# Storing y block by block, loading the third stage's weight slots later, and spreading its operand fills over two steps

## What was changed

y is stored in four blocks of 384 KB instead of one transfer of 1,536 KB, and the semaphore counts go from 16 to 64 for each y. Two blocks go in products 5 and 6 of the same step, two in products 0 and 1 of the next. Slots 0, 1 and 2 are loaded in products 2, 4 and 6 of step 41, slots 3 to 7 in slots 0, 3, 6, 9 and 12 of step 42 (before: 0 to 4 in products 2 to 6, and 5, 6, 7 in slots 1, 6, 11). Slot 2 is split in slots 4 and 5 of step 42 and not in 0 and 2. The third stage's fills for the next group get places of their own.

```diff
     def filled_at(f, slot):
-        at_slot = SECOND_FILL if f == 1 else {4: 0, 11: 1, 12: 2, 15: 3, 16: 4, 19: 5, 22: 6} if f < 6 else {3: 0, 5: 1, 7: 2, 9: 3, 11: 4, 13: 5, 15: 6}
+        at_slot = SECOND_FILL if f == 1 else {4: 0, 11: 1, 12: 2, 15: 3, 16: 4, 19: 5, 22: 6} if f < 6 else {3: 0, 5: 1, 7: 2, 9: 3, 11: 4, 13: 5, 15: 6} if f < 12 else {3: 0, 5: 1, 12: 2, 15: 3, 16: 4, 20: 5, 22: 6}
+    def rest_filled_at(f, slot):
+        return {4: 0, 6: 1, 13: 2, 16: 3, 18: 4, 20: 5, 23: 6}.get(slot) if f >= 12 else None
...
-                (1, 2): ((42, 0), (42, 2)), (1, 3): ((42, 7), (42, 9)), (1, 4): ((42, 9), (42, 12)), (1, 5): ((43, 7), (43, 9)),
+                (1, 2): ((42, 4), (42, 5)), (1, 3): ((42, 7), (42, 9)), (1, 4): ((42, 9), (42, 12)), (1, 5): ((43, 7), (43, 9)),
...
-                sp.wait_ge(y_stored[s % 2], 16 * (s // 2 + 1))
+                sp.wait_ge(y_stored[s % 2], 64 * (s // 2 + 1))
...
-        def store_y(s):
-            sp.wait_ge(comb, comb_no(B0 + s, K11, 1))
-            sp.wait_ge(c21_copied, 2 * s + 2)
-            sp.dma_start(y_dram[s], ob[:, s % 2]).then_inc(y_stored[s % 2], 16)
+        def store_y(s, i):
+            if i == O21:
+                sp.wait_ge(c21_copied, 2 * s + 2)
+            else:
+                sp.wait_ge(comb, comb_no(B0 + s, {O12: K12, O22: K22, O11: K11}[i], 1))
+            sp.dma_start(y_dram[s, :, i], ob[:, s % 2, i]).then_inc(y_stored[s % 2], 16)
...
-                if s > 0 and o == 1:
-                    store_y(s - 1)
+                if o in (5, 6):
+                    store_y(s, (O12, O22)[o - 5])
+                if s > 0 and o in (0, 1):
+                    store_y(s - 1, (O11, O21)[o])
...
-                if m == C0 and slot == 2:
-                    store_y(NSB - 1)
+                if m == C0 and slot in (1, 2):
+                    store_y(NSB - 1, (O11, O21)[slot - 1])
...
# vector
-                if j == 3 and s < NSB - 1 and filled_at(f, slot) is not None:
-                    fill_lo(f, filled_at(f, slot))
-                if j == 0 and s > 0 and filled_at(f - 1, slot + 14) is not None:
-                    fill_lo(f - 1, filled_at(f - 1, slot + 14))
+                if j == 3 and s < NSB - 1 and rest_filled_at(f, slot) is not None:
+                    fill_lo(f, rest_filled_at(f, slot))
+                if j == 0 and s > 0 and rest_filled_at(f - 1, slot + 14) is not None:
+                    fill_lo(f - 1, rest_filled_at(f - 1, slot + 14))
...
# gpsimd
-            if s == NSB - 1 and o in (2, 3, 4, 5, 6):
+            if s == NSB - 1 and o in (2, 4, 6):
                 pool.wait_ge(prod, prod_no(C0 - 1, o - 1, 1))
-                load_slot(o - 2)
+                load_slot(o // 2 - 1)
...
-                if m == C0 and slot in (1, 6, 11):
-                    if slot == 1:
-                        pool.wait_ge(prod, prod_no(C0 - 1, 6, 1))
-                    load_slot(5 + slot // 5)
+                if m == C0 and slot in (0, 3, 6, 9, 12):
+                    pool.wait_ge(prod, prod_no(m, slot // 2, 0) if slot > 0 else prod_no(C0 - 1, 6, 1))
+                    load_slot(3 + slot // 3)
```

More of the change, by code:

```diff
@@ L1269, in snap_down @@
                 if s >= 2:
-                    act.wait_ge(y_stored[s % 2], 16 * (s // 2))
+                    act.wait_ge(y_stored[s % 2], 64 * (s // 2))
                 elif s == 0 and st == 0:
@@ L1314, in snap_c @@
             if m < C0 + 2 and which == S1 and st == 0:
-                act.wait_ge(y_stored[m % 2], 16 * (NSB // 2))
+                act.wait_ge(y_stored[m % 2], 64 * (NSB // 2))
             if m >= C0 + 2 and which == S1:
```

## What the kernel has to compute

```python
x = attention(q, k, v)                     # (4608, 512), softmax in chunks of 64
xn = x / sqrt(mean(x * x) + 1e-6) * rms_g
g = xn @ w_gate
y = (g / (1 + exp(-g)) * (xn @ w_val)) @ moe_w_out
h = y @ moe2_w_in
out = (h * clip(h + 3.0, 0.0, 6.0) / 6.0) @ moe2_w_out
```

## Baseline

| | |
|---|---|
| time, median of 3 runs | 1632.48 us (1631.77 to 1633.53) |
| profiled execution, its own time | 1638.92 us |
| its span in the trace | 1637.1 us |
| granted clock of TensorE, mean | 0.997 |
| TensorE busy | 1601.3 us, 98% |
| DVE, ACT, Pool busy | 64%, 52%, 48% |
| TensorE's waits between 860 and 960 us | one, 2.5 us, for DVE's `hl_b` |
| TensorE's waits between 960 and 1240 us | 0.9 us, three, for DVE's `ub` |
| landing of `hl_b` loads, median over the kernel | 5.8 us |

### One profiled run, no edit

One profiled execution on the slowest core, in us unless ns is written; L12 is line 12 of the kernel. 1 busy time (PEld: TensorE's weight loads), 2 busy tenths in 40 slices (PEclk: granted clock), 3 DMA queues, 4 the chain that ended last, 5 costly groups with the idle time before them and its releaser, 6 DMA issues.

```text
span 1637.1 us, 29677 instructions
## 1 busy us (share of the span) xinstructions
PE 1601.3 (98%) x11308; PEld 1567.7 (96%) x11310; DVE 1041.6 (64%) x1433; ACT 859.0 (52%) x1341; POOL 789.3 (48%) x779
## 2 busy tenths in 40 slices
PE   7799999999999999999999999999999999999999
PEld 5688999999999999999999999999999999999999
DVE  5877877868655554854454776665666775455454
ACT  5676776655544444544444565554655644434432
POOL 2753544457866664432320387687576630231231
PEclk9999999999999999999999999999999999999999
DMA  9786877545465556989997756657558986776674
GB/s 176 175 192 162 202 175 185 165 129 181 152 238 189 207 198 233 349 307 325 325 318 273 258 202 236 231 181 253 203 184 279 369 278 202 225 225 206 211 229 135
DMA packets 336190, 366.88 MB, mean 224 GB/s; under 512 B 187312, under 2 KB 299696, under 8 KB 332848
## 3 DMA queue, kind: packets, MB, share of 16 engines
q1 hardware_dynamic: 319744, 334.16, 64.7%
q0 software_dynamic: 8800, 28.85, 5.1%
q10 hardware_dynamic: 7504, 1.97, 0.8%
HBM read 200.80 MB, written 164.10 MB: 223 GB/s over the span
## 4 chain that ended last, share of the span: by engine, by line
PE 83%; DMA 4%; SPq 3%; ACT 3%; issue 3%; DVE 2%; POOL 2%; ACTq 0%; DVEq 0%; POOLq 0%
PE bx L1008 14%; PE by L1008 13%; PE bx L1010 13%; PE bx L1009 13%; PE by L1010 13%; PE by L1009 13%; DMA hl_b<-h_scratch 2%; SPq L595 1%; PE att L977 1%; PE att L986 1%; PE att L933 1%; DMA hl_d<-u_scratch 1%; DVE tx L1558 1%; PE att L956 1%; SPq L602 1%
## 5 line engine op out<-in xcount | busy, mean ns | idle before, releaser
L1008 PE MATMUL bx<-tx,wr 128*128 128x384 f32 x840 | 285.7, 340 | 9.4 <-DVE tx L1558 5.6
L1008 PE MATMUL by<-tx,wr 128*128 128x384 f32 x840 | 285.9, 340 | 2.0 <-DVE wr L1572 1.2
L1010 PE MATMUL by<-tx,wr 128*128 128x384 f32 x840 | 281.3, 335 | 0.0
L1009 PE MATMUL by<-tx,wr 128*128 128x384 f32 x840 | 281.2, 335 | 0.0
L1010 PE MATMUL bx<-tx,wr 128*128 128x384 f32 x840 | 281.2, 335 | 0.0
L1009 PE MATMUL bx<-tx,wr 128*128 128x384 f32 x840 | 281.2, 335 | 0.0
L1610 DVE TENSOR_TENSOR hl_d<-hl_d 128x1536 fp32r<-128x1536 f32 x84 | 146.5, 1779 | 91.8 <-ACT hl_d L1304 91.7
L1931 POOL DMA_DIRECT2D out_dram<-ot x128 | 70.2, 557 | 248.3 <-DVE ot L1633 245.8
L1610 DVE TENSOR_TENSOR hl_b<-hl_b 128x1152 fp32r<-128x1152 f32 x84 | 118.9, 1429 | 109.2 <-ACT hl_b L1304 108.5
L1304 ACT ACTIVATE hl_d<-hl_d 128x1536 fp32r<-128x1536 f32 x84 | 123.3, 1486 | 113.0 <-DMA hl_d<-u_scratch 113.0
L1008 PEld LDWEIGHTS bx<-tx,wr 128*128 128x128 f32 x840 | 157.9, 188 | 15.0 <-DVE tx L1558 8.0
(11 more groups left out here) (206 smaller groups left out, 3758.1 us busy)
## 6 DMA issues: line engine op xcount, KB each, us to landing
hl_d<-u_scratch SPq DMA_DIRECT2D x84, 768.0 KB, 4.5
hl_b<-h_scratch SPq DMA_DIRECT2D x84, 576.0 KB, 5.8
u_scratch<-ut SPq DMA_DIRECT2D x48, 576.0 KB, 3.7
h_scratch<-ht SPq DMA_DIRECT2D x36, 576.0 KB, 3.5
u_scratch<-ub SPq DMA_DIRECT2D x96, 192.0 KB, 3.2
u_scratch<-ub SPq DMA_DIRECT2D x48, 384.0 KB, 2.5
h_scratch<-vb SPq DMA_DIRECT2D x72, 192.0 KB, 3.1
h_scratch<-vb SPq DMA_DIRECT2D x36, 384.0 KB, 3.0
```

Source lines behind the costliest of these rows:

```text
L1008: pe.matmul(dst, w_hi, m_hi, start=start, stop=False, skip_group_check=not opens)
L1009: pe.matmul(dst, w_hi, m_lo, start=False, stop=False, skip_group_check=not opens)
L1010: return pe.matmul(dst, w_lo, m_hi, start=False, stop=stop, skip_group_check=not opens)
```

## Forecast, written ahead of the run

TensorE, busy for 98% of the span, was taken to bound the kernel, so only what starves it counts. Sum: 1632.5 - 4.3 + 0.7 + 0.9 - 0.2 = 1629.6 us, range 1625.5 to 1635.

## Timing with the edit

The edit cost 0.92% of the run time.

The changed kernel takes 1649.59 us (median, 1647.14 to 1650.87) against 1633.01 us before: ratio 1.0092, interval 1.0071 to 1.0113. It is slower, not the 3 us faster that was forecast. The profiled executions have spans of 1645.3 us and 1637.1 us.

A forecast was written before the change was run, and what follows sets the result against it.

The forecast's parts named there:

- The spread fills find hardly a wait to remove: Later in the third stage, where TensorE waits 0.9 us in all, the spread fills were to save 0.2 us.
- The 4.3 us are removed: Second stage, product between the Pool requests of slots 2 and 3: its loss to waiting and lower clock goes, 4.3 us.
- The two new waits: Seventh product's operand halves 0.7 us late behind slot 1's splitting; third stage's first step, last product's combination 0.9 us later.
- The strongest way to the other side: Slots 1 and 3 land in 9.4 us, each holding TensorE 3 to 4 us, clock falls: about 1638 us; slower given 0.16.

## Review

### Why the prediction was wrong

**The main cause.** The change made the kernel 16.6 us slower at the median because the last of the seven fills of each group of four steps moved from slot 1 to slot 9 of the group's first step. SyncE asks for the next y (1,536 KB) only when all seven fills are done with the old one, and it works in program order. So the request went out 13.4 us and not 6.4 us after the step began (by ACT's first relu), and the stores of the operands behind it 13.7 and not 8.6 us. Behind the load these stores took 8.2 us to land; with the load cut to 4 KB, 2.9. ACT could not copy into their buffers and TensorE waited 10.3 us in all, with some more lost at the lower clock. Three runs show it: with the new fills alone the kernel took 1648.4 us (1631.7 before); with no fill moved and only the request made as late, 1657.5 us (1634.9 before); with everything changed but the request cut to 4 KB, 1632.9 us, equal to the kernel before (ratio 0.999, 0.9977 to 1.0003).

**"The spread fills find hardly a wait to remove; I count 0.2 us" was the step that failed.** It is true that there was little to gain: 0.9 us of waits in the stretch. The step counted only what the fills could bring, not what waited for the last of them. The late request added 14.9 us to four steps, where the term had -0.2. The rows for it were at hand: the next y was requested 6.4 us into the step, its followers landed 1.4 us before ACT needed them, and the request's condition counts all seven fills. Stores issued 5.1 us later could not fit in 1.4 us. Apart from the request the term was nearly right. With the late request cut to 4 KB, the 23 steps from the third stage's first relu to its last took 337.6 us with the new fills; with the fills in their old places and the rest of the change they took 338.4, one trace each.

**"The 4.3 us are removed" was mostly one execution's accident.** The forecast took a gap of 10.57 us between two Pool requests, against 6.24, from the one profiled execution of the kernel before, which at 1638.92 us was itself 6 us above the median. Two traces of kernels with the same second stage (the new fills alone, and the late request alone) show that product at 6.25 us and the worst one at 6.61 and 6.90 us: 0.4 to 0.7 us is what there was in them. Much of the crowding was that execution's too: in the same two traces the halves of `hl_b` landed in 7.0 and 7.5 us, not 11.4, and the slots in 9.2 and 9.9. The change did relieve it, to 5.8 us for the halves and 7.1 for the slots, and that was worth nearly nothing.

**The two new waits, 0.7 us for the seventh product's operands behind the splitting of slot 1 and 0.9 us for slot 3, requested late behind Pool's sums, came with about the right sum, but not with these sizes.** From Pool's request for the last slot ahead of its sums to the third stage's first relu the changed kernel takes 936.63 - 915.00 = 21.63 us, the kernel with the fills alone 936.71 - 916.93 = 19.78: 1.85 us more, against 1.6 forecast. The last matmul on `hl_b` starts 922.17 - 915.00 = 7.17 us after the request, with the fills alone 922.54 - 916.93 = 5.61: so the seventh product lost 1.6 us, more than twice the 0.7. TensorE waited 0.8 and 0.2 us for its two halves and lost the rest around these waits. Only 0.3 us are left for the third stage's first step and slot 3, a third of the 0.9. That the two errors cancel is luck. With 0.4 to 0.7 us gained against them, the y blocks and slots should cost about 1.3 us; with the fills back in their old places and the rest of the change kept, the kernel took 1.0007 of the time before (0.9993 to 1.0021), which agrees and is no measurable difference.

**The strongest way to the other side, slots landing slowly (1638 us), did not come.** The loss had a cause that the forecast did not name.

**What the runs did not settle.** TensorE's four waits of 10.3 us account for most of the 14.9 us, but the lower clock's part was not measured by itself. Two steps of the third stage that together took 2.3 us over 2 x 14.56 in the kernel before, and again in the one with the fills put back, were regular to 0.2 us in the changed kernel, but also in the kernel with only the request made late, whose fills are the old ones; so no run shows that the spread fills removed this. Whether a condition that counts only the fills that read `xr` would let the fills be spread at no cost was not tried.

### What to carry to other kernels

Before moving an instruction later, list who waits for its semaphore, transfers above all, and then what stands behind these in the same engine's order; a large load just ahead of smaller stores can delay every one of them, as it did here. Compare the new lateness with the margin: when the store landed against when its buffer was needed. And a gap that only one trace shows, in an execution above the median, should be checked against neighbours of the same kind before it is booked as a gain.

### What the runs showed of the hardware

Two stores of 384 KB queued directly behind a load of 1,536 KB on the same engine's queue took 8.2 us to land, about as long as the load itself (7.3 us); behind a load of 4 KB they took 2.9 us, and issued 1 us ahead of the large load, 3.0 us. The Trainium skill, "DMA: Bandwidth & Descriptors", section "Queues, rings and completion order", says that on each DMA engine descriptors are consumed in ring order, though completion is not first in, first out for the DMAs of one issuing engine. The first half agrees with these landings; no run here bears on the second.

In the changed kernel idle stretches of TensorE of 2.7 and 2.8 us were followed by a granted clock of 0.68 and 0.66 in windows of 5 us, and their steps lost 4.6 and 4.5 us. After stretches of 2.3 and 2.4 us the windows stayed at 1.00, and the steps lost 2.9 us each. One of 3.1 us, in the kernel with only the request made late, was followed by 0.63, with 0.69 in the window in which it ended. The length of the wait alone does not settle it: in the kernel with the new fills alone a wait of 2.4 us, ending at 1003.29 us, came with a clock of 0.85 and then 0.80, and its step lost 4.2 us.
